# Gate preparation in smaller pieces, and another order of work on GpSimd

**Trace summary.** The page is one execution under the profiler, slowest core; times in us unless marked ns, Lnnn a source line. Parts: engine busy times, 40 slices in busy tenths (PEclk is TensorE's granted clock), DMA queues, the critical chain, the costliest instruction groups (busy, mean ns, idle before and its releaser), DMA issues.

```text
span 339.1 us, 6687 instructions
## 1 busy us (share of the span) xinstructions
PE 317.7 (94%) x2674; PEld 274.5 (81%) x2674; DVE 179.6 (53%) x344; ACT 138.3 (41%) x288; POOL 95.4 (28%) x108
## 2 busy tenths in 40 slices
PE   4659988998899998999999999999999999999995
PEld 4637766776764435999999999999999999999995
DVE  7996867766443217645353444354454454453533
ACT  5455464464221235444444354344344344322230
POOL 5376666551000005013424113324113334100000
PEclk9957999999999999999999999999999999999999
DMA  6999999989998999940000000000000000001102
GB/s 150 310 295 254 297 286 262 298 248 298 299 284 265 301 332 319 314 131 0 2 0 2 0 3 1 0 2 0 2 0 2 0 0 2 0 22 58 56 23 79
DMA packets 20887, 44.06 MB, mean 130 GB/s; under 512 B 1736, under 2 KB 15752, under 8 KB 20376
## 3 DMA queue, kind: packets, MB, share of 16 engines
q1 hardware_dynamic: 19880, 37.05, 37.9%
q10 hardware_dynamic: 976, 6.59, 6.4%
HBM read 41.67 MB, written 1.97 MB: 129 GB/s over the span
## 4 chain that ended last, share of the span: by engine, by line
PE 71%; DVE 3%; issue 1%; ACT 1%; DVEq 0%; ACTq 0%
PE psum L1183 17%; PE psum L1184 17%; PE psum L1185 16%; PE psum L1168 7%; PE psum L1099 3%; PE psum L1121 3%; PE psum L926 2%; PE psum L1154 1%; PE psum L1156 1%; PE psum L1074 1%; PE psum L1113 1%; DVE c_t L844 1%; PE psum L1159 0%; DVE x_s L760 0%; DVE x_s L755 0%
## 5 line engine op out<-in xcount | busy, mean ns | idle before, releaser
L903 DVE SCALAR_TENSOR_TENSOR h_lo<-psum,h_hi 128x512 fp32r<-128x512 f32 x96 | 66.3, 691 | 104.2 <-ACT h_hi L629 104.2
L1183 PE MATMUL psum<-w_hi,h_hi 128*128 128x320 f32 x384 | 119.9, 312 | 1.2 <-DVE h_lo L903 1.2
L1184 PE MATMUL psum<-w_lo,h_hi 128*128 128x320 f32 x384 | 119.1, 310 | 0.0
L1185 PE MATMUL psum<-w_hi,h_lo 128*128 128x320 f32 x384 | 118.4, 308 | 0.0
L629 ACT ACTIVATE h_hi<-psum 128x512 fp32r<-128x512 f32 x96 | 57.4, 598 | 115.6 <-PE psum L1168 115.6
L1183 PEld LDWEIGHTS psum<-w_hi,h_hi 128*128 128x128 f32 x384 | 72.2, 188 | 4.1 <-DVE h_lo L903 3.8
L1184 PEld LDWEIGHTS psum<-w_lo,h_hi 128*128 128x128 f32 x384 | 72.4, 188 | 3.7
L1185 PEld LDWEIGHTS psum<-w_hi,h_lo 128*128 128x128 f32 x384 | 72.5, 189 | 0.0
L1168 PE MATMUL psum<-c_t,g_mix 128*128 128x512 f32 x96 | 37.8, 396 | 0.3 <-DVE g_mix L872 0.3
L466 POOL TENSOR_TENSOR w_lo<-ring,w_hi 128x320 fp32r<-128x320 f32 x24 | 21.1, 880 | 50.5 <-ACT w_hi L608 50.5
L460 POOL TENSOR_TENSOR w_lo<-ring,w_hi 128x512 fp32r<-128x512 f32 x12 | 15.4, 1303 | 62.3 <-ACT w_hi L585 62.3
(11 more groups left out here) (151 smaller groups left out, 372.0 us busy)
## 6 DMA issues: line engine op xcount, KB each, us to landing
ring<-in_w2a SPq DMA_DIRECT2D x12, 640.0 KB, 18.8
ring<-in_w1a SPq DMA_DIRECT2D x6, 1024.0 KB, 21.3
ring<-in_w2b SPq DMA_DIRECT2D x8, 640.0 KB, 11.7
ring<-in_w1b SPq DMA_DIRECT2D x4, 1024.0 KB, 10.2
nat_s<-in_nat ACTq DMA_DIRECT2D x4, 968.0 KB, 10.4
qk_s<-in_qk_t ACTq DMA_DIRECT2D x8, 320.0 KB
late<-in_w2a SPq DMA_DIRECT2D x4, 640.0 KB, 14.5
late<-in_w1a SPq DMA_DIRECT2D x2, 1024.0 KB, 14.7
```

The costliest lines, as they stand in the source:

```text
L903: dve.scalar_tensor_tensor(out=h_lo[:, i % HB], in0=bank[i % 2][:], scalar=0.0, in1=h_hi[:, i % HB], op0=ALU.max, op1=ALU.subtract)\
L1183: pe.matmul(o, hi, w2_hi[:, f, :], start=(f == 0), stop=False)
L1184: pe.matmul(o, hi, w2_lo[:, f, :], start=False, stop=False)
L1185: ins = pe.matmul(o, lo, w2_hi[:, f, :], start=False, stop=(f == FT - 1))
```

**Timings so far.**

| what | value |
|---|---|
| time, median of 3 runs | 341.01 us (340.55 to 344.15) |
| profiled execution: time, span | 340.86 us, 339.1 us |
| busy share of the span: TensorE, VectorE, ScalarE, GpSimd | 94%, 53%, 41%, 28% |
| granted TensorE clock 10 to 16, 16 to 28, 28 to 34, 34 to 140 us | 0.98, 0.50, 0.89, 1.00 |
| TensorE busy in 16 to 22, 22 to 28, 28 to 34, 34 to 40 us | 5.03, 3.06, 5.79, 6.00 us |
| gate steps on VectorE, 512 columns: maximum scan, three differences, sum scan, key gates | 1.27; 0.83, 0.94, 1.00; 1.54; 1.35 us |
| the same with 128 columns, first part | 0.41; 0.28, 0.27, 0.28; 0.41; 0.28 us |

**Task.**

```python
for t in range(S):                       # S = 768, q, k, v: (2, 8, 768, 40)
    m_new = np.maximum(f_gate[:, :, t] + m, i_gate[:, :, t])
    f_stab = np.exp(f_gate[:, :, t] + m - m_new)
    i_stab = np.exp(i_gate[:, :, t] - m_new)
    m = m_new
    C = f_stab * C + i_stab * (vt outer kt)
    n = f_stab * n + i_stab * kt
    y[:, :, t] = sigmoid(o_gate) * (C @ qt) / max(|n . qt|, 1)
...
x = soft_mixture(y)                      # 8 experts, 4 slots each
out = sum(p[:, e] * relu(x @ w1[e]) @ w2[e] for e in range(4))
```

**Patch.** The gates past column 255 are prepared in two parts of 256 columns. The maxima of the third part stand in round 0, its sums in round 1, its splits in round 2; those of the fourth in rounds 3, 5, and 6 to 7. Buffers for them are 256 columns wide and partly laid over others. Two clears move from VectorE to GpSimd, two others to the start of VectorE's work; one small copy moves from VectorE to ScalarE. On GpSimd the key products of a round come ahead of the rows, and the rows are made one round ahead of their use instead of two. The dummy matmuls in rounds 0 and 1 are 6 and 12 instead of 4 and 4.

```diff
-        part = [slice(0, P), slice(P, 2 * P), slice(2 * P, S)]
-        part_of = lambda c: min(c, 2)
+        part = [slice(0, P), slice(P, 2 * P), slice(2 * P, 4 * P), slice(4 * P, S)]
+        part_of = lambda c: (0, 1, 2, 2, 3, 3)[c]
+        wide = lambda p: part[p].stop - part[p].start
...
         def _(pool):
             for slot in range(2):
                 pool.memset(qk_s[slot][32:64, 0], 0.0).then_inc(pool_zero, 1)
+            pool.memset(u_s[64:96], 0.0).then_inc(u_zero, 1)
+            pool.memset(g_r[0:32].bitcast(F32), 0.0).then_inc(u_zero, 1)
...
             def spread_rows(hf):
-                if b == 0 and c < 3:
-                    pool.wait_ge(g_done, c + 1)
+                if b == 0:
+                    pool.wait_ge(g_done, part_of(c) + 1)
...
-                if hf + 2 < NHF:
-                    spread_rows(hf + 2)
                 if c < NC - 1:
                     if b == 0:
                         nat_here(pool, c)
...
                                            ALU.mult).then_inc(kw_ready, 1)
+                if 1 <= hf < NHF - 1:
+                    spread_rows(hf + 1)
...
         def _(act):
+            act.activation(const_s[64:P, 2 * P:2 * P + 10], const_s[0:64, 2 * P:2 * P + 10], ACT.Copy)\
+                .then_inc(const_two, 1)
...
                     if hf == 0:
                         gates_high(1)
-                        parities(2)
-                    if hf == 1:
-                        gates_high(2)
+                        parities(2, NC)
                     if c >= 1:
-                        if hf == 2:
-                            act.wait_ge(gu_done, 6)
                         act.wait_ge(spread_ready, hf - 1)
...
+                if hf in (2, 6):
+                    gates_high(hf // 4 + 2)
                 if hf >= 3:
                     turned(hf - 3)
...
         def _(dve):
-            link(dve.memset(cut[:], 1.0))
-            link(dve.memset(cut[:, :, 0:1], 0.0))
-            dve.memset(u_s[64:96], 0.0)
-            dve.memset(g_r[0:32].bitcast(F32), 0.0)
-            link(dve.memset(g_s[:, 0:1], 0.0))
+            dve.memset(ones[:], 1.0)
+            link(dve.memset(m_s[:, 0:1], 0.0))
+            dve.memset(st_b[32:64, :], 0.0)
+            dve.memset(out_b[32:64, :], 0.0).then_inc(out_cleared, 1)
             dve.wait_ge(gates_in, 16)
...
             def maxima(p):
+                n = wide(p)
+                if p:
+                    link(dve.tensor_copy(m_s[:, 0:1], m_s[:, wide(p - 1):wide(p - 1) + 1]))
+                link(dve.tensor_tensor_scan(m_s[:, 1:n + 1], f_in[:, part[p]], i_in[:, part[p]],
+                                            m_s[:, 0:1] if p else GBIG, ALU.add, ALU.max))
+                dve.tensor_tensor(i_in[:, part[p]], i_in[:, part[p]], m_s[:, 1:n + 1], ALU.subtract)\
                     .then_inc(i_ready, 1)
...
             def gate_sums(p):
+                n = wide(p)
+                link(dve.tensor_tensor(g_s[:, 0:n], f_in[:, part[p]], m_s[:, 0:n], ALU.add))
+                link(dve.tensor_tensor(g_s[:, 0:n], g_s[:, 0:n], m_s[:, 1:n + 1], ALU.subtract))
+                if p == 0:
+                    link(dve.memset(g_s[:, 0:1], 0.0))
+                for t in range(0, n, P):
+                    ins = dve.tensor_tensor_scan(g_cum[:, t:t + P], ones[:], g_s[:, t:t + P], 0.0,
+                                                 ALU.mult, ALU.add)
+                ins.then_inc(gcum_ready, 1)
...
             maxima(0)
-            forget_gates(0)
             gate_sums(0)
-            key_gates(0)
...
             gates_low(0)
-            keys_low(0)
             maxima(1)
-            forget_gates(1)
             gate_sums(1)
-            key_gates(1)
-            dve.memset(st_b[32:64, :], 0.0)
-            dve.memset(out_b[32:64, :], 0.0).then_inc(out_cleared, 1)
-            maxima(2)
...
             for i in range(NHF + 2):
+                if i == 7:
+                    gates_low(3)
...
                 if i == 0:
                     gates_low(1)
-                    keys_low(1)
-                    forget_gates(2)
-                    gate_sums(2)
-                    key_gates(2)
-                if i == 1:
+                if i == 2:
                     gates_low(2)
-                    keys_low(2)
+                if i in (0, 3):
+                    maxima(i // 3 + 2)
+                if i in (1, 5):
+                    gate_sums(i // 4 + 2)
...
                 if i < 2:
-                    warm(4)
+                    warm(6 + 6 * i)
```

More of the change, by code:

```diff
@@ L86, in mixture_kernel @@
         pr_s = sb(att, "pr_s", [P, 2, 4, P])
[L88 to L95, removed]
         e_t = sb(att, "e_t", [P, 4, P])
@@ L102, in mixture_kernel @@
         l_max = sb(att, "l_max", [P, NL])
+        with ExitStack() as gt:
+            kept_x = sb(gt, "kept_x", [P, 5, DM])
+            g_cum = sb(gt, "g_cum", [16, 2 * P])
+            ones = sb(gt, "ones", [16, P])
+            m_s = sb(gt, "m_s", [16, 2 * P + 1])
+            fi = sb(gt, "fi", [16, 2, S])
         x_s = sb(att, "x_s", [P, NT, DM])
@@ L136, in mixture_kernel @@
         u_ready = sem("u_ready")
+        u_zero = sem("u_zero")
         ident_in = sem("ident_in")
@@ L238, in mixture_kernel @@
         d_q = num_t[:, 0:3, :]
+        u_s = l_q[:, NL - 2:NL, :].rearrange("p q t -> p (q t)")
+        g_s = st_tmp[0:16].rearrange("p h d -> p (h d)")[:, 0:2 * P]
         token = lambda hf: (hf % 2) * NC + hf // 2
@@ L411, in _ @@
                 pool.memset(qk_s[slot][32:64, 0], 0.0).then_inc(pool_zero, 1)
+            pool.memset(u_s[64:96], 0.0).then_inc(u_zero, 1)
+            pool.memset(g_r[0:32].bitcast(F32), 0.0).then_inc(u_zero, 1)
             pool.wait_ge(pool_zero, 2)
+            pool.wait_ge(u_zero, 2)
             pool.wait_ge(const_two, 1)
@@ L478, in _, with parities @@
             act.wait_ge(const_in, 16)
-            def parities(p):
-                n = part[p].stop - part[p].start
-                act.activation(gu[0:64, :, part[p]], mark[0:64].unsqueeze(2).to_broadcast([64, 2, n]),
+            act.activation(const_s[64:P, 2 * P:2 * P + 10], const_s[0:64, 2 * P:2 * P + 10], ACT.Copy)\
+                .then_inc(const_two, 1)
+            def parities(p0, p1):
+                n = P * (p1 - p0)
+                act.activation(gu[0:64, :, P * p0:P * p1], mark[0:64].unsqueeze(2).to_broadcast([64, 2, n]),
                                ACT.Copy).then_inc(gu_marks, 1)
@@ L485, in gates_high @@
                 act.wait_ge(gcum_ready, p + 1)
-                act.activation(g_r[0:16, part[p]], g_cum[:, part[p]], ACT.Copy).then_inc(gr_hi, 1)
+                if p == 0:
+                    act.wait_ge(u_zero, 2)
+                act.activation(g_r[0:16, part[p]], g_cum[:, 0:wide(p)], ACT.Copy).then_inc(gr_hi, 1)
                 act.wait_ge(u_ready, p + 1)
                 for a in range(2):
-                    act.activation(gu[64:96, a, part[p]], u_s[64:96, part[p]], ACT.Copy,
+                    act.activation(gu[64:96, a, part[p]], u_s[64:96, 0:wide(p)], ACT.Copy,
                                    scale=mark[64:96, a:a + 1]).then_inc(gu_hi, 1)
-            parities(0)
+            parities(0, 1)
             act.activation(g_x[32:64].rearrange("p b r t -> p (b r) t"),
@@ L496, in _ @@
             gates_high(0)
-            parities(1)
+            parities(1, 2)
             act.activation(marks[0:64], const_s[0:64, 2 * P + 10:CONST], ACT.Copy).then_inc(marks_ready, 1)
@@ L665, in _ @@
             f_in, i_in = fi[:, 0, :], fi[:, 1, :]
-            cuts = cut[:].rearrange("p c t -> p (c t)")
             def maxima(p):
[L669 to L677, removed]
+                n = wide(p)
@@ L678, in forget_gates @@
+                if p:
[3 more added lines that the diff above has]
+                dve.tensor_tensor(i_in[:, part[p]], i_in[:, part[p]], m_s[:, 1:n + 1], ALU.subtract)\
                     .then_inc(i_ready, 1)
-                link(dve.tensor_tensor(g_s[:, now], f_in[:, now], m_s[:, last], ALU.add))
@@ L680, in forget_gates @@
-                link(dve.tensor_tensor(g_s[:, now], g_s[:, now], m_s[:, now], ALU.subtract))
             def gate_sums(p):
[L683 to L687, removed]
+                n = wide(p)
+                link(dve.tensor_tensor(g_s[:, 0:n], f_in[:, part[p]], m_s[:, 0:n], ALU.add))
@@ L688, in key_gates @@
+                link(dve.tensor_tensor(g_s[:, 0:n], g_s[:, 0:n], m_s[:, 1:n + 1], ALU.subtract))
+                if p == 0:
+                    link(dve.memset(g_s[:, 0:1], 0.0))
[3 more added lines that the diff above has]
+                ins.then_inc(gcum_ready, 1)
                 dve.wait_ge(gcum_ready, p + 1)
                 dve.wait_ge(i_ready, p + 1)
-                dve.tensor_tensor(u_s[64:80, part[p]], i_s[:, part[p]], g_cum[:, part[p]], ALU.subtract)\
-                    .then_inc(u_ready, 1)
+                if p == 0:
+                    dve.wait_ge(u_zero, 2)
@@ L693, in gates_low @@
```

(23 more changed lines are left out.)

**Estimate beforehand.** Experts run back to back on TensorE behind the attention rounds, so the end moves by as much as the attention stage ends earlier. The sum -4.5 + 3 = -1.5 us gave 339.3 us, range 335.5 to 342.5.

**Outcome.** Run time went up by 0.89%.

| | kernel before | with the change |
|---|---|---|
| executions | 21 | 21 |
| median | 341.26 us | 346.93 us |
| fastest, slowest | 339.60, 361.37 us | 342.09, 353.69 us |
| ratio to the kernel before | 1 | 1.0089 (1.0057 to 1.0120) |

The change makes the kernel slower: by 0.9% in the ratio (341.26 us become 344.3), by 1.7% in the medians.

What follows compares the result with a forecast made beforehand.

Steps and rivals of the forecast that it cites:

- The gain at the start: Rounds 1 and 2 near 6 us gain 2.5 and 1.5 us; clears and half the gates leaving round 0, perhaps 0.5: some 4.5.
- 1 each for VectorE in rounds 3 and 5: Rounds 3 and 5: VectorE has little idle time for the later gate columns; 1 us lost in each.
- 1 for rows behind key products that wait for a transfer: On GpSimd, next-round rows stand behind key products that may wait for a transfer, 1.86 us in one case; 1 us lost.
- the sum of -1.5 us: Whole kernel: 4.5 us gained at the start less 3 us given back in later rounds, so 1.5 us faster.
- The rival that I named: Rows one round ahead set every round: 0.6 us more in nine rounds, plus VectorE's 2 us; 344 us; only chance given: slower by over 1%, 0.10.

**Why the prediction was wrong.**

The main cause: the change makes TensorE wait for 1.5 to 2.2 us in rounds that it bounds, and behind these waits its clock falls to 1.2 GHz (granted 0.50) for up to 13.6 us, with TensorE busy 13.89 of 14.00 us. With only dummy matmuls added in three such waits, 8, 9 and 6 of them, the ratio to the kernel before went from 1.0089 to 0.9983 (0.9950 to 1.0017). The forecast was 339.3 us and 335.5 to 342.5, 1.5 us (0.4%) faster by its sum (which gives 339.4 us from the profiled 340.86); the median was 346.93. The kernel with the waits filled agrees with a gain of that size, the change itself does not.

- **The gain at the start came, and was larger than forecast.** I had 4.5 us, from key products ahead of the rows and from the gates of columns 512 to 767 taken out of rounds 0 and 1. With the waits filled, round 3 began at 25.90 us against 31.66: 5.76 us. The clock is part of it, and the forecast had no term for that either: it stayed at 1.00 where the kernel before ran at half clock from 16 to 29 us. The change has more dummy matmuls there, 6 and 12 in rounds 0 and 1 instead of 4 and 4; what they alone are worth was not measured. Neither half of the change does this alone: with the order on GpSimd alone round 3 began at 31.17 us, with the gates in pieces alone at 30.98.
- **The rounds at full clock gave back about what was forecast, in part by luck.** I charged 3 us: 1 each for VectorE in rounds 3 and 5, 1 for rows behind key products that wait for a transfer. With the waits filled, 2.02 us of the lead were left at round 11, so 3.74 us went. The table shows where, by the starts of the rounds in both timelines (us from round to round):

| round to round | 3-4 | 4-5 | 5-6 | 6-7 | 7-8 | 8-9 | 9-10 | 10-11 |
|---|---|---|---|---|---|---|---|---|
| before | 5.30 | 6.93 | 5.11 | 6.03 | 6.65 | 6.03 | 5.02 | 5.96 |
| change, waits filled | 6.02 | 6.94 | 5.52 | 7.35 | 6.64 | 6.24 | 5.44 | 6.62 |

Behind the sums of round 5 it is 1.32 us from round 6 to 7; there, too, the rows run beside a step of VectorE that takes 1.01 us instead of 0.59, so not all of it is the sums. The same step beside the rows is the 0.41 and 0.42 of rounds 5 and 9; in round 10 the rows run beside the query product (1.56 instead of 0.69). These collisions, some 1.5 us in rounds 5, 9 and 10, were not in the forecast, which had the 3 us for other reasons. So the sum of -1.5 us was near what the rounds do at full clock (-2.0), and two executions at full clock to the end took 339.35 and 339.60 us.
- **The step that failed is that the sum had no term for TensorE's clock.** The forecast added a gain of 4.5 us and a charge of 3 us and nothing else. It took every round at the length that it had in the kernel before, at a granted clock of 1.00, although the page showed 0.50 from 16 to 28 us behind waits. There the low clock cost little, because TensorE had work for 8.09 of 12 us. The change moved the low clock into rounds in which TensorE is never idle: its round 3 took 8.87 us at half clock and 6.02 at full. An amount of low clock is not a price: the kernel before, at a mean of 0.98, took 340.86 us, and executions of the change at 0.978 and 0.980 took 343.35 and 345.80.
- **The rival that I named had the right part, and its time, but not the mechanism.** It let rows made only one round ahead lengthen nine rounds by 0.6 us each, to 344 us. By the ratio the change took 344.3 us, which is luck: at full clock the rounds of the table are longer by 0.47 us in the mean, and still the kernel is no slower than before. Nor does a loop through the rows show in every round there: TensorE waited for rows 0.32 and 0.55 us in rounds 4 and 5 and for none past them, and the two rounds that kept their length are those in which the query product already ran beside the rows in the kernel before (1.58 and 1.01 us). The order on GpSimd alone, on the kernel before, took 347.11 us (ratio 1.0106), and there the rows lose in two ways. They come late: key products waited 2.42 us for a transfer, TensorE 1.88 us for the rows behind them, and the clock was low for 3.4 us. I had priced that wait at 1 us. And they run beside the query product of round 10, which took 1.55 us instead of 0.69; TensorE then waited 1.52 us instead of 0.67, and the clock was low for 10.3 us.
- **I looked for one part to blame, and there are two.** With the order on GpSimd put back and only the gates in pieces left, the kernel took 345.12 us (1.0086): TensorE waited 1.69 and 1.67 us for VectorE, and its clock fell, from 27 to 34 and from 58 to 65 us.
- **Open:** which waits are followed by low clock. A wait of 1.19 us at the start of the second mixture was, in the profile of the change with the three waits filled; one of 1.18 us at the same place in the kernel before was not (TensorE had waited 0.75 us shortly ahead of the first, 0.25 us ahead of the second). The wait of 1.53 us in round 11 was followed by 10.2 us of low clock in the change and by none in the change without the last 256 columns of gates. So a wait makes low clock possible here and not certain. The profile of the change is of an execution of 353.69 us; where the clock is low in its faster ones, no profile shows. How much the late gates or the distance of the rows cost by themselves at full clock was not isolated.

**What to carry to other kernels.**

Before work is moved from an idle stretch into one that TensorE bounds, ask which waits of TensorE the move makes there and read the granted clock behind waits of that length: here waits of 1.2 to 2.2 us were in most cases, not in all, followed by low clock of up to 13.6 us, and what that costs depends on what TensorE has to do in it. A few dummy matmuls sized to the wait are a cheap test of whether a loss is the clock.

**What the runs showed of the hardware that was not expected.**

Low clock has no fixed length, and the length of the wait ahead of it does not set it: 13.6 us behind the first wait of the change, under 4 us behind that of 1.88 us in the kernel with the order on GpSimd alone (0.57 in the mean of 43 to 47 us), 10.2 us or none behind waits of 1.53 us at the same place.

In the first microseconds the granted clock and the durations do not fit together. Timeline of the kernel after, TensorE, the same dummy matmuls at two times:

```profile
4.48 3.78 PE L921 MATMUL psum<-const_s 128*128 128x128 f32 x16 [4.48 <-DMA const_s<-in_const]
...
15.16 2.84 PE L921 MATMUL psum<-const_s 128*128 128x128 f32 x24
```

At 4.48 us one instruction takes 0.236 us, at 15.16 us 0.118, and the clock is given as 1.00 at both. In this execution dummies were still slow at 10.33 us (12 in 2.76 us), in the profile with the waits filled by 8, 9 and 6 dummies 12 took 1.50 us at 9.87; there round 1 began at 14.11 us against 15.55. So the start alone differs by over a microsecond between executions. The same section of the Trainium skill ("TensorE: Matmul & The Clock Gate", part 1) warns that the clock's events in profiles have been unreliable; these rows fit that.

GpSimd beside VectorE cost some 0.9 us for one instruction (1.56 us for the query product of round 10 with the waits filled, 0.69 in the kernel before). The kernel before has the same collision in round 4 (1.58 us). The Trainium skill ("SBUF — State Buffer", section "SBUF: two separate sides") calls the port pair that the two share an exclusive lock: whichever of them starts first, VectorE with two inputs in the buffer as here, holds it for the whole instruction. The trace agrees: 0.69 us and most of the 1.03 us of the rows add up to that.
